# Attention stage: the first turns of the pipeline written out, in an order of their own, on every engine and in the transfer queue

## What was changed

Early turns written out.

Before, every engine ran its turn in a loop from p = -2 or -3 on, with the parts of absent pairs left out. Now the turns up to p = 0 are straight lists, with an order of their own on ScalarE, VectorE, TensorE, GpSimd and in the transfer queue, and the loop begins at p = 1. In the loop itself ScalarE's copy of the last half unit stands ahead of its table load, and the two table loads of a turn have narrower conditions: the logarithm table is loaded only where pair p + 2 exists, the sine table only where pair p + 1 exists. The work on each tile is the same.

```diff
--- before.py
+++ after.py
@@ -200,12 +200,22 @@
             load_qk(0)
             load_v(0)
             load_a(1)
+            load_a(2)
             load_qk(1)
             load_v(1)
-            for p in range(-2, NP + 2):
+            load_a(3)
+            load_carry(0)
+            store_decay(0)
+            load_decay(0)
+            load_a(4)
+            load_carry(1)
+            store_decay(1)
+            load_decay(1)
+            load_qk(2)
+            for p in range(1, 15):
                 n = 2 * p
                 store_x(n - 4)
-                if 2 <= p + 4 < NP:
+                if 5 <= p + 4 < NP:
                     load_a(p + 4)
                 if 0 <= p + 1 < NP - 2:
                     load_carry(p + 1)
@@ -216,9 +226,9 @@
                     load_v(p + 1)
                 if has(p + 1):
                     load_decay(p + 1)
-                if 2 <= p + 2 < NP:
+                if 3 <= p + 2 < NP:
                     load_qk(p + 2)
-                if p == 0:
+                if p == 1:
                     sp.wait_ge(zeroed, 1)
                     sp.dma_start(x_rows[B * S:B * S + P], router.zero_rows[:]).then_inc(s_zero, 16)
                 if NP - 4 <= p < NP:
@@ -317,15 +327,51 @@
             act.wait_ge(e_norm, 1)
             act.activation(e1[1][:], e1[0][:], ACT.Sqrt).then_inc(e_norm, 1)
             act.wait_ge(init, 1)
-            for p in range(-2, NP + 3):
+            act.preload_act_table_set("natural_log_exp_and_others")
+            log_a_re(0)
+            inverse_a_re(0)
+            act.preload_act_table_set("trig_and_small")
+            phase(0)
+            act.preload_act_table_set("natural_log_exp_and_others")
+            log_secant(0)
+            whole_turns(0)
+            eps_over_magnitude(0)
+            log_a_re(1)
+            whole_turns(1)
+            inverse_a_re(1)
+            decays(0)
+            frac_abs(0)
+            decays(1)
+            log_secant(1)
+            act.preload_act_table_set("trig_and_small")
+            cosine(0)
+            sine(0)
+            phase(1)
+            act.preload_act_table_set("natural_log_exp_and_others")
+            eps_over_magnitude(1)
+            whole_turns(2)
+            copy_out(0, 0)
+            log_a_re(2)
+            inverse_a_re(2)
+            copy_out(0, 1)
+            decays(2)
+            whole_turns(3)
+            copy_out(1, 0)
+            log_secant(2)
+            decays(3)
+            frac_abs(1)
+            eps_over_magnitude(2)
+            act.preload_act_table_set("trig_and_small")
+            cosine(1)
+            for p in range(1, 15):
                 n = 2 * p
                 if has(p):
                     sine(p)
                 if has(p + 1):
                     phase(p + 1)
-                if has(p + 1) or has(p + 2):
+                copy_out(n - 1, 1)
+                if has(p + 2):
                     act.preload_act_table_set("natural_log_exp_and_others")
-                copy_out(n - 1, 1)
                 if has(p + 2):
                     log_a_re(p + 2)
                 square(n - 5)
@@ -345,7 +391,7 @@
                 copy_out(n + 1, 0)
                 if has(p + 2):
                     eps_over_magnitude(p + 2)
-                if has(p + 1) or has(p + 2):
+                if has(p + 1):
                     act.preload_act_table_set("trig_and_small")
                 if has(p + 1):
                     cosine(p + 1)
@@ -382,11 +428,15 @@
                                        dec[:, n].unsqueeze(2).to_broadcast([WIDE, H, D]), ALU.mult
                                        ).then_inc(st_ready, 1)
 
-            for p in range(-2, NP + 1):
+            tangent(0)
+            tangent(1)
+            tangent(2)
+            for p in range(1, 13):
+                n = 2 * p
                 if has(p + 2):
                     tangent(p + 2)
-                update(2 * p - 1)
-                update(2 * p)
+                update(n - 1)
+                update(n)
 
 
         @block.vector
@@ -546,7 +596,39 @@
 
             prepare_experts()
             dve.wait_ge(init, 1)
-            for p in range(-3, NP + 2):
+            hold_a_re(0)
+            tangent_squared(0)
+            log_max(0)
+            finish_turning()
+            log_magnitude(0)
+            frac_turns(0)
+            hold_a_re(1)
+            log_gate(0)
+            frac_turns(1)
+            tangent_squared(1)
+            log_max(1)
+            decay_k(0)
+            decay_q(0)
+            log_magnitude(1)
+            q_parts(0)
+            k_parts(0)
+            hold_a_re(2)
+            log_gate(1)
+            frac_turns(2)
+            k_parts(1)
+            q_parts(1)
+            take_update(0)
+            mask(0, 0)
+            tangent_squared(2)
+            frac_turns(3)
+            log_max(2)
+            log_magnitude(2)
+            mask(0, 1)
+            hold_a_re(3)
+            decay_k(1)
+            decay_q(1)
+            take_update(1)
+            for p in range(1, 15):
                 n = 2 * p
                 if has(p + 1):
                     log_gate(p + 1)
@@ -561,8 +643,6 @@
                 frac_turns(n + 2)
                 if has(p + 2):
                     log_max(p + 2)
-                if p == -2:
-                    finish_turning()
                 if has(p + 3):
                     hold_a_re(p + 3)
                 mask(n - 1, 1)
@@ -578,15 +658,14 @@
                 if has(p + 1):
                     decay_q(p + 1)
                 take_update(n + 1)
-                if p == NP - 1:
+                if n == NU - 2:
                     judge()
                 copy_y(n - 1)
                 mask(n, 1)
                 if has(p + 1):
                     decay_k(p + 1)
-                if p == NP:
-                    dve.wait_ge(summed, 1)
-                    dve.tensor_copy(flag[:], psG).then_inc(stored, 1)
+            dve.wait_ge(summed, 1)
+            dve.tensor_copy(flag[:], psG).then_inc(stored, 1)
             dve.wait_ge(stored, 1)
 
 
@@ -696,7 +775,25 @@
             pe.wait_ge(init, 1)
             pe.wait_ge(cleared, 1)
             pe.wait_ge(back_ready, 1)
-            for p in range(-1, NP + 2):
+            phase_sum(0)
+            phase_sum(1)
+            decay_sum(0)
+            decay_sum(1)
+            phase_sum(2)
+            turn_qk(0, 0)
+            update(0)
+            decay_sum(2)
+            turn_qk(0, 1)
+            phase_sum(3)
+            scores(0, 0)
+            turn_qk(1, 0)
+            decay_sum(3)
+            update(1)
+            scores(0, 1)
+            turn_qk(1, 1)
+            scores(1, 0)
+            outputs(0)
+            for p in range(1, 14):
                 n = 2 * p
                 update(n)
                 phase_sum(n + 2)
```

## The program it belongs to

```python
def _attn_ref(q, k, v, a_re, a_im):               # (B, H, S, D) = (4, 8, 768, 48)
    mag = np.sqrt(a_re * a_re + a_im * a_im)
    scale = np.minimum(mag, 0.999) / (mag + 1e-06)
    a_re_n, a_im_n = (a_re * scale, a_im * scale)
    for t in range(S):
        ar, ai = (a_re_n[:, :, t, :, None], a_im_n[:, :, t, :, None])
        new_re = ar * S_re - ai * S_im
        new_im = ar * S_im + ai * S_re
        kv = np.einsum('bhd,bhe->bhde', k[:, :, t], v[:, :, t])
        S_re, S_im = (new_re + kv, new_im)
        y[:, :, t] = np.einsum('bhd,bhde->bhe', q[:, :, t], S_re)
    return y.astype(np.float32)

# then: x = y as (3072, 384); x = _moe_ref(x, ...), 8 experts, 384 -> 1024 -> 384
#       out = max(x @ w1, x @ w2, x @ w3) @ w_out,  384 -> 768 -> 384
```

## Baseline

| | before |
|---|---|
| time, median of 3 (lowest to highest) | 910.44 us (908.69 to 916.25) |
| profiled execution: its own time / span | 911.78 us / 910.0 us |
| mean granted TensorE clock | 0.976 |
| busy, share of the span: TensorE (PE) | 91% |
| VectorE (DVE) | 54% |
| ScalarE (ACT) | 41% |
| GpSimd (POOL) | 20% |

### Its profile

One profiled execution on the slowest core, in us unless ns is written; L12 is line 12 of the kernel. 1 busy time (PEld: TensorE's weight loads), 2 busy tenths in 40 slices (PEclk: granted clock), 3 DMA queues, 4 the chain that ended last, 5 costly groups with the idle time before them and its releaser, 6 DMA issues. The chain is left out here.

```text
span 910.0 us, 16249 instructions
## 1 busy us (share of the span) xinstructions
PE 828.5 (91%) x5552; PEld 723.0 (79%) x5553; DVE 494.9 (54%) x794; ACT 376.3 (41%) x583; POOL 181.7 (20%) x239
## 2 busy tenths in 40 slices
PE   0589999999926999999999999989999999999996
PEld 0377888888925899999989999868888888888886
DVE  4699999998667663563555233624333333323222
ACT  3899988998533343243244122413121111111110
POOL 5211322231003222222222221130012021202011
PEclk9799999999967999999999999999999999999999
DMA  9356757676602742441873212011001010100000
GB/s 182 62 115 127 146 107 141 134 166 157 192 30 74 282 154 69 177 171 54 163 149 107 83 36 70 19 44 36 9 27 44 18 43 17 52 17 17 9 27 35
DMA packets 172852, 81.05 MB, mean 89 GB/s; under 512 B 149188, under 2 KB 164428, under 8 KB 172792
## 3 DMA queue, kind: packets, MB, share of 16 engines
q1 hardware_dynamic: 166520, 63.30, 27.7%
q0 software_dynamic: 6272, 16.94, 6.7%
HBM read 64.40 MB, written 15.79 MB: 88 GB/s over the span
## 5 line engine op out<-in xcount | busy, mean ns | idle before, releaser
L1606 PE MATMUL ebank<-yT,w_part 128*128 128x512 f32 x648 | 158.3, 398 | 4.5 <-PEq L903 4.5
L1606 PEld LDWEIGHTS ebank<-yT,w_part 128*128 128x128 f32 x648 | 123.2, 190 | 33.8 <-issue 4.9
L1055 PE MATMUL ebank<-w_part,xT 128*128 x558 | 139.5, 404 | 2.5 <-DVE xT L1197 1.4
L1087 PE MATMUL ebank<-w_part,hidT 128*128 x744 | 135.9, 338 | 2.2 <-DVE hidT L1208 2.2
L1087 PEld LDWEIGHTS ebank<-w_part,hidT 128*128 128x128 f32 x744 | 131.3, 188 | 5.3 <-issue 2.8
L1055 PEld LDWEIGHTS ebank<-w_part,xT 128*128 128x128 f32 x558 | 104.5, 192 | 25.7 <-issue 3.4
L1145 ACT ACTIVATE hidT<-ebank 128x512 fp32r<-128x512 f32 x62 | 33.7, 595 | 152.7 <-PE ebank L1069 152.6
L1759 ACT ACTIVATE top<-ebank 128x512 f32<-128x512 f32 x36 | 21.4, 598 | 153.8 <-PE ebank L1606 140.9
L1783 DVE TENSOR_TENSOR top<-ebank,top 128x512 f32<-128x512 f32 x36 | 24.9, 692 | 109.7 <-PE ebank L1606 99.4
L1678 POOL DMA_INDIRECT out_dram<-ob,token x24 | 23.3, 969 | 240.5 <-DVE ob L1803 240.5
L1606 PE MATMUL ebank<-yT,c_hi 128*128 128x512 f32 x216 | 62.4, 398 | 0.0
(11 more groups left out here) (232 smaller groups left out, 1506.1 us busy)
## 6 DMA issues: line engine op xcount, KB each, us to landing
wbuf<-in_moe_w_dram SPq DMA_DIRECT2D x16, 1536.0 KB, 8.8
yt<-y_rows SPq DMA_DIRECT2D x6, 770.0 KB
are<-in_a_re_dram SPq DMA_DIRECT2D x12, 384.0 KB, 3.7
aim<-in_a_im_dram SPq DMA_DIRECT2D x12, 384.0 KB, 5.0
kt<-in_k_dram SPq DMA_DIRECT2D x12, 384.0 KB, 4.1
qt<-in_q_dram SPq DMA_DIRECT2D x12, 384.0 KB, 5.8
vt<-in_v_dram SPq DMA_DIRECT2D x12, 384.0 KB, 4.2
x_rows<-xo SPq DMA_DIRECT2D x24, 192.0 KB, 3.3
```

Source lines behind the costliest of these rows:

```text
L1055: ins = pe.matmul(psH[b][:], xT[x_part][:, p, k], w1s[w_part][:, bass.ds(half, 1), k, b * BANK:(b + 1) * BANK].rearrange("p a f -> p (a f) ...
L1087: ins = pe.matmul(psY, hidT[h_part][:, c], w2s[w_part][:, bass.ds(half, 1), c].rearrange("p a d -> p (a d)"), start=n + c == 0, stop=n == ...
L1606: ins = pe.matmul(self.psU[f % 2][j][:], self.weight(j, a)[:, k, f * P:(f + 1) * P], self.yT(p, b)[:, k], start=n + k == 0, stop=n == 2 an ...
```

## A guess before measuring

The prediction took VectorE to bound the attention from about 50 us on, so the gain was reaching turn p = 1 sooner. Sum: 910.4 - 6.2 (start) - 1.2 (table load) = 903.0 us, range 898.5 to 908.5.

## Timing with the edit

The edit saved 0.83% of the run time.

| | before | after |
|---|---|---|
| time, median of 8 (lowest to highest) | 913.43 us (908.69 to 916.25) | 905.27 us (902.04 to 907.21) |
| ratio after / before, 95% interval | | 0.9917 [0.9899, 0.9935] |
| profiled execution, span | 910.0 us | 903.2 us |
| mean granted TensorE clock | 0.976 | 0.973 |
| PE / DVE / ACT / POOL busy, share of the span | 91 / 54 / 41 / 20% | 92 / 54 / 42 / 20% |

Faster by 0.8%, some 7 to 8 us. The two traces can be laid on one another at five marks of the attention; each time is the start of that instruction.

What follows compares the result with a forecast made beforehand.

Steps and rivals of the forecast that it cites:

- The squared tangent first lets its logarithm start near 16 us, and the sine of pair 0 near 28.5: Before turn p = 1: pair 0's logarithm starts near 16 us instead of 19.1, its sine near 28.5 instead of 35.99.
- 16 us of VectorE's instructions and 1 us of waits: VectorE from pair 0's sine to turn p = 1: log gate of pair 2 near 46 us instead of 52.37, 6.2 saved.
- A saturated VectorE carries the gain to the end: Attention from turn p = 1 on: VectorE, always busy, carries the 6.2 us saved to the attention's end.
- One table load fewer near the end, 1.2 us: Near the attention's end: one table load of 1.28 us goes where VectorE waits 1.78 us for scores; 1.2 us gained.
- The rest of the program moves with the attention's end: Behind the attention: the rest of the program follows the attention's end and moves with it; no further gain counted.
- The strongest way to lose, late decays in the transfer queue: Early turns: decays and later q and k land late, VectorE stalls; some 12 us lost against 7 gained, 915 us; slower 0.03.

## Afterwards

### Why the prediction was right, and where its steps missed

The prediction was 903.0 us, 7.4 us below the time before; measured were 905.27 against 913.43 us, a ratio of 0.9917 [0.9899, 0.9935], and 7.61 us at the end of the attention. The mechanism was right: an earlier start of turn p = 1, carried on by a busy VectorE. That the size came out so near was in part luck. Forecast were 6.2 us from the start and 1.2 us from a table load near the end; measured were 6.82 us from the start, 0.78 us from a turn that the prediction had left out, and nothing from the table load.

**Main cause.** The attention is limited by VectorE from turn p = 1 on (10.00 of 10.00 us busy from 50 to 60 us), so what counts is when that turn begins, and before it VectorE and ScalarE stood idle by their order. VectorE clamped pair 1's gates, whose load lands only at 17 to 18 us, ahead of pair 0's squared tangent, whose input was there at 13.9; ScalarE idled 7.28 us behind it and then did the arctangent and its two table loads (3.4 us) on the path. In the kernel before:

```profile
12.09 1.80 POOL L372 TENSOR_TENSOR tan<-aim,rinv 128x768 f32<-128x768 f32 x1
...
18.11 0.95 DVE L518 CUSTOM_DVE_ANT_0 tsq<-tan 128x768 f32<-128x768 f32 x1
...
21.92 1.28 ACT L349 ACT_TABLE_LOAD   x1
23.21 0.84 ACT L295 ACTIVATE phi<-tan 128x768 f32<-128x768 f32 x1
24.07 1.28 ACT L327 ACT_TABLE_LOAD   x1
25.37 0.84 ACT L277 ACTIVATE lnr<-are 128x768 f32<-128x768 f32 x1
```

With the squared tangent first and the arctangent in the wait, the logarithm of pair 1 starts at 20.34 instead of 25.37 us: 5.03 of the 7.61 us that the attention ends earlier. In the kernel before with the squared tangent and log magnitude of pair 0 moved ahead and nothing else, that logarithm started 4.19 us earlier and the attention ended 3.61 us earlier. With ScalarE's and VectorE's lists put back up to that logarithm, and every other written-out list kept, it started 4.41 us later than in the changed kernel and the kernel took as long as before (ratio 0.9995 [0.9983, 1.0006]); but up to 3.4 of the 7.1 us that it lost at the attention's end are a misfit between the old head and TensorE's new order, so this ratio alone does not price the head. TensorE's new order was not changed by itself in any run; what it adds to the other lists is open.

**The second part** comes between there and the sine of pair 0, 2.74 us more. ScalarE reaches the logarithm of pair 1's squared tangent 4.88 us after that of its gates, 5.67 before: 0.79 us. Before, the clamp of pair 2 stood ahead of pair 1's squared tangent and took 2.16 us, beside GpSimd's tangent product, where others take 0.55:

```profile
27.40 2.31 POOL L372 TENSOR_TENSOR tan<-aim,rinv 128x768 f32<-128x768 f32 x1 [13.51 <-ACT rinv L281]
...
27.97 2.16 DVE L509 TENSOR_SCALAR are<-are 128x768 f32<-128x768 f32 x1
...
30.05 0.94 DVE L518 CUSTOM_DVE_ANT_0 tsq<-tan 128x768 f32<-128x768 f32 x1
```

In the new list that clamp comes behind pair 0's products, at 30.82 us, and the squared tangent starts at 24.22 us, when its product is there. When only pair 0's squared tangent was moved in the kernel before, the clamp of pair 2 waited 2.26 us for its load ahead of pair 1's squared tangent. The other 1.95 us lie behind that logarithm, where pair 1's second exponential and the absolute value of pair 0's phases no longer stand ahead of the sine (4.95 us to the sine before, 3.00 after). With that exponential put back, the sine started 2.17 us later and the attention ended 1.49 us later.

**The sum closes.** 5.03 + 2.74 - 0.95 + 0.78 = 7.60 us at turn p = 2, and 7.61 at the last x tile: from turn p = 2 on, the turns take the same time in both kernels (186.58 and 186.57 us from there to the last x tile). The 0.95 and the 0.78 are told below.

Step by step:

- *The squared tangent first lets its logarithm start near 16 us, and the sine of pair 0 near 28.5.* Right: 16.12 and 28.22 us.
- *From that sine, 16 us of VectorE's instructions and 1 us of waits lead to the log gate of pair 2 near 46 us, 6.2 us saved.* The mark was right (45.55, 6.82 saved), and that was luck, for both terms were wrong: VectorE was busy 13.35 us of the 17.33 us from the sine to the gate and idle 3.98, of which 2.89 are one wait for the first scores. The kernel before took 16.38 us for this stretch, with 13.23 busy, so 0.95 us was given back. VectorE is not the limit there; TensorE is, whose first chain runs without a pause, and the prediction did not look at it. In the changed kernel TensorE has a granted clock of 0.50 in the middle of that chain (32 to 34 us) and takes 8.75 us from the start of the phase sum of pair 1 to VectorE's first mask; in three variants with the clock at 1.00 the same work took 7.40, 7.48 and 7.99 us. By that, 0.76 to 1.35 us of it is the clock, and the rest is TensorE's own chain. The clock does not set the two kernels apart, for the kernel before had 0.50 in its first chain too:

```profile
38.00:40.00 2.00, 2.00 (x33) 1.73 (x34) 1.24 (x2) 1.70 (x2) 0.00 (x0) 0.50 0.35 3
```

  There the first mask stood later in VectorE's list, at 48.91 us, and waited for nothing.
- *A saturated VectorE carries the gain to the end.* Right from turn p = 2 on. In turn p = 1 itself 0.78 us came on top, unforeseen: it took 16.51 us against 17.29. Some 0.6 us of it is one collision with GpSimd's tangent product. Before, the clamp (VectorE) ran beside the product and took 2.16 us:

```profile
58.44 2.34 POOL L372 TENSOR_TENSOR tan<-aim,rinv 128x768 f32<-128x768 f32 x1 [13.82 <-ACT rinv L281]
...
59.04 2.16 DVE L509 TENSOR_SCALAR are<-are 128x768 f32<-128x768 f32 x1
...
61.72 0.94 DVE L497 TENSOR_TENSOR Kcs<-kt,wave 128x768 f32<-128x768 f32 x1
```

  After, it took 0.54 us and the k parts behind it 1.97 us instead of 0.94:

```profile
51.36 2.89 POOL L418 TENSOR_TENSOR tan<-aim,rinv 128x768 f32<-128x768 f32 x1 [14.04 <-ACT rinv L291]
...
52.02 0.54 DVE L559 TENSOR_SCALAR are<-are 128x768 f32<-128x768 f32 x1
...
53.09 1.97 DVE L547 TENSOR_TENSOR Kcs<-kt,wave 128x768 f32<-128x768 f32 x1
```

  The variants bear this out: with the clamp of pair 1 put back, or the exponential put back ahead of the sine, the clamp in turn p = 1 took 2.17 us again and the turn 17.15 and 17.20 us, so some 0.6 us of the 1.69 and of the 1.49 us that these two lost at the attention's end is this collision, and not the price of the moved instruction. It hangs on when the two engines meet and was not aimed at. The Trainium skill (SBUF, "Who interferes with whom") says that VectorE's copies and tensor-scalar operations in their two-port modes, and tensor-tensor operations with two SBUF inputs, contend with GpSimd for a pair of ports that they share. The stretched clamp and the stretched k parts agree with it; the clamp at 0.54 us, which starts 0.66 us after the product's recorded start, does not by itself, but recorded spans of GpSimd are rough. The last 0.18 us is a wait for the sine of pair 1 that is gone.
- *One table load fewer near the end, 1.2 us.* Wrong: 0.0 us. In the kernel before with only the loop's edits (copy ahead of the load, narrower conditions) the ratio was 1.0000 [0.9988, 1.0012]. Two things failed. The load was not removed: pair 11 still needs an exponential, and a load of 1.28 us now stands directly ahead of it, put there by the compiler. And ScalarE was not what VectorE waited for: its copies start earlier, then ScalarE waits 1.36 us for a phase sum, and the wait for scores is 1.78 us in both kernels.
- *The rest of the program moves with the attention's end.* Right as far as one can tell, for profiled executions differ by more than the effect: the part behind the last x tile took 653.8 us before and 654.6 after in the profiled executions, and 649.9 to 651.4 in the six variants.
- *The strongest way to lose, late decays in the transfer queue.* It did not happen: the decays of pair 0 were sent for at 30.88 us, landed about 2.3 us later, and VectorE used them at 35.14 us without a wait. With the queue's head put back to the old order the kernel lost nothing (ratio 0.9908 [0.9890, 0.9926]). The loads of pair 2's gates can stand on either side of q, k and v of pair 1.

**How the parts combine.** They don't add. The squared tangent moved alone in the old lists brought 3.61 us at the attention's end (in the times only 0.24%, 2.2 us; where the other 1.4 us went is open), while taking it back out of the new lists cost 1.69 us: 2.39 at the sine, 1.27 got back by a shorter wait for scores, 0.57 lost to the collision in turn p = 1. In the old lists it frees ScalarE for the arctangent as well; in the new ones the arctangent is already in the wait, and what is lost is only the shift of one chain.

### What to carry to other kernels

A software pipeline that starts as its steady loop with parts left out keeps the loop's order in the one stretch where nothing is saturated; look there for an instruction that waits for a load ahead of one whose data has arrived, and for table loads that could stand in a wait. Here the gain reached the end because the loop behind is bound by VectorE, whose turn p = 1 starts earlier, and a wait for TensorE's first chain gave 0.95 us of it back. Before trusting a mark that came out right, check its terms: here too much work and too few waits cancelled. Before counting a dropped table load, ask which later function still needs that table.

### What the runs showed of the hardware

- **The clock after a pause is not a matter of the pause's length alone.** TensorE stood idle 5.75 us before the phase sum of pair 1 in the changed kernel, its granted clock fell to 0.50 in that pause and was 0.50 from 30 to 34 us, in the work that followed. With the sine put back behind the exponential it stood idle 7.37 us and had 1.00 throughout.

Timeline of TensorE, the changed kernel:

```profile
29.83 1.65 PE L760 MATMUL bank<-phi,causal_turn 128*128 128x384 f32 x2 [5.75 <-ACT phi L305]
```

and the variant with the sine later:

```profile
32.01 1.65 PE L760 MATMUL bank<-phi,causal_turn 128*128 128x384 f32 x2 [7.37 <-ACT phi L305]
```

  The runs do not show what decides between the two.

- **A table load costs its 1.28 us and nothing more here.** In the changed kernel one starts at 14.82 us, 0.02 us after the recorded end of the arctangent, and the next function at 16.12. The Trainium skill (ScalarE: Activation LUTs, "What ACT_TABLE_LOAD costs") gives about 1283 ns for the load, which the trace confirms, and as much again for a drain, which no row here shows on the path.
